# Denominator sums through DRAM, operand fills earlier in the queue, and the empty-row product after the fourth value product

### Which function is being tuned?

```python
q_bits = (np.einsum('bhsd,dk->bhsk', q, proj) > 0)
k_bits = (np.einsum('bhsd,dk->bhsk', k, proj) > 0)
mask = q_bucket[:, :, :, None] == k_bucket[:, :, None, :]
scores = np.where(mask, scale * np.matmul(q, k.transpose(0, 1, 3, 2)), -1000000000.0)
scores = scores - np.max(scores, axis=-1, keepdims=True)
attn = np.exp(scores)
attn = attn / (np.sum(attn, axis=-1, keepdims=True) + 1e-09)
x = np.matmul(attn, v)
...
h = x @ w_in                      # first MLP
g = np.maximum(h, 0.0) + alpha * np.minimum(h, 0.0)
x = g @ w_out
...
g = P / (Q + 1e-06)               # second MLP, P and Q polynomials of h
out = g @ w_out
```

### What does the change do?

The sums of each head, not their reciprocals, are stored (`store_sums`). Once a pair, both heads' sums are read back to 128 partitions of 2x6 (`turn_sums`), inverted there in one operation (`reciprocals`), stored (`store_rows`) and spread. In SyncE's queue `fill_a_hi` stands ahead of the store, `fill_stats` behind it, and `fill_a_pen` next. ScalarE makes `hi` behind chunk 1 and not behind chunk 4, and GpSimd makes `lo` right behind `pen`, with `normalise` and `x_low` last. `empty_rows` follows the product of chunk 3; the fills that waited for the end of a head (`s_head`) now wait for it (`s_rows`).

```diff
 def build_program(nc, qk, v, proj, w_in1, w_out1, alpha, w_in2, w_out2, a, b, consts, out):
+    den_dram = nc.dram_tensor("den_scratch", (PAIRS, 2, S), F32, kind="Internal").ap()
     rden_dram = nc.dram_tensor("rden_scratch", (PAIRS, 2, S), F32, kind="Internal").ap()
...
         x32, rden_bc = work[:, 0:S], work[:, S:2 * S]
+        den = sb_in(outer, "den", [P, 2, KC])
+        rden = sb_in(outer, "rden", [P, 2, KC])
         guard = sb_in(outer, "guard", [P, 1])
         s_sums = sem("s_sums")
-        s_rden = [sem(f"s_rden{u}") for u in range(2)]
-        s_rst = [sem(f"s_rst{u}") for u in range(2)]
+        s_dst = [sem(f"s_dst{u}") for u in range(2)]
+        s_den = sem("s_den")
+        s_rden = sem("s_rden")
+        s_rst = sem("s_rst")
         s_rbc = sem("s_rbc")
...
-        def store_rows(sp, u, j, row):
-            sp.wait_ge(s_rden[u], j + 1)
-            dst = rden_dram[bass.ds(j, 1)].rearrange("a u (n t) -> (a u n) t", n=4)[4 * u:4 * u + 4]
-            sp.dma_start(dst, row[0:P:QUARTER_ROWS]).then_inc(s_rst[u], 16)
+        def store_sums(sp, u, j, h, row):
+            sp.wait_ge(s_sums, h + 1)
+            dst = den_dram[bass.ds(j, 1)].rearrange("a u (n t) -> (a u n) t", n=4)[4 * u:4 * u + 4]
+            sp.dma_start(dst, row[0:P:QUARTER_ROWS]).then_inc(s_dst[u], 16)
+        def turn_sums(sp, j):
+            for u in range(2):
+                sp.wait_ge(s_dst[u], 16 * (j + 1))
+            if due(j):
+                sp.wait_ge(s_rden, j)
+            for u in (1, 0):
+                src = den_dram[bass.ds(j, 1)].rearrange("a u s -> (a u) s")[u:u + 1].rearrange("a (p c) -> (a p) c", c=KC)
+                sp.dma_start(den[:, u], src).then_inc(s_den, 16)
+        def store_rows(sp, j):
+            sp.wait_ge(s_rden, j + 1)
+            dst = rden_dram[bass.ds(j, 1)].rearrange("a u (p c) -> p (a u) c", c=KC)
+            sp.dma_start(dst, rden[:]).then_inc(s_rst, 16)
...
+            sp.wait_ge(s_rst, 16 * (j + 1))
             for u in range(2):
-                sp.wait_ge(s_rst[u], 16 * (j + 1))
-            for u in (1, 0):
                 src = rden_dram[bass.ds(j, 1)].rearrange("a u s -> (a u) s")[u:u + 1]
...
-        def reciprocal(dve, u, h, row):
-            dve.wait_ge(s_sums, h + 1)
-            dve.reciprocal(row, row).then_inc(s_rden[u], 1)
+        def reciprocals(dve, j):
+            dve.wait_ge(s_den, 32 * (j + 1))
+            if due(j):
+                dve.wait_ge(s_rst, 16 * j)
+            dve.reciprocal(rden[:], den[:]).then_inc(s_rden, 1)
...
             s_pv = sem("s_pv")
-            s_head = sem("s_head")
+            s_rows = sem("s_rows")
             s_evac = sem("s_evac")
...
                     if due(g - 1):
-                        sp.wait_ge(s_head, g - 1)
+                        sp.wait_ge(s_rows, g - 1)
                     sp.dma_start(q1[u][0:D].bitcast(F32), hi[u][0:D].bitcast(F32)).then_inc(s_b_in[u], 16)
...
                     if due(g - 1):
-                        sp.wait_ge(s_head, g - 1)
+                        sp.wait_ge(s_rows, g - 1)
                     dst = q2[slot][STAT_ROW:STAT_END].rearrange("n (c p) -> n c p", c=KC)
...
                         h = 2 * j + u
+                        first = isinstance(j, int) and j == 0
                         if left == 1 and u == 0:
                             stage_early(2)
-                        if left or u == 0:
-                            fill_stats(1 - u, j + u)
                         if left > 1:
...
                             load_v(u, j + 1)
-                        if isinstance(j, int) and j == 0:
+                        if first:
                             stage_early(u)
...
                             stage_early(3)
-                        if not (isinstance(h, int) and h == 0):
-                            store_rows(sp, 1 - u, j - 1 + u, den_row[1 - u][:])
+                        if first and u == 0:
+                            fill_stats(1 - u, j + u)
                         if left > 1 or (left == 1 and u == 0):
-                            fill_a(1 - u, j + 1 + u)
-                        if u == 0 and not (isinstance(j, int) and j == 0):
-                            spread(sp, j - 1)
+                            fill_a_hi(1 - u, h + 3)
+                        if not (first and u == 0):
+                            store_sums(sp, 1 - u, j - 1 + u, h - 1, den_row[1 - u][:])
+                        if (left or u == 0) and not (first and u == 0):
+                            fill_stats(1 - u, j + u)
+                        if left > 1 or (left == 1 and u == 0):
+                            fill_a_pen(1 - u, h + 3)
+                        if u == 0 and not first:
+                            turn_sums(sp, j - 1)
                         if left:
                             fill_b_hi(u, j + 1)
+                        if u == 0 and not first:
+                            store_rows(sp, j - 1)
                         if left:
                             fill_b_lo(u, j + 1)
+                        if u == 0 and not first:
+                            spread(sp, j - 1)
...
                         pe.wait_ge(s_vhi, h + 1)
+                        if isinstance(h, int) and h == 0:
+                            pe.wait_ge(s_first_sum, 1)
+                        if due(h):
+                            pe.wait_ge(s_evac, h)
                     for i in range(2):
                         m = pe.matmul(ps_o[OUT[i], 0, 0:HALF], v_use[slot][:, c], p[c][:, i * HALF:(i + 1) * HALF],
-                                      start=False, stop=(c == KC - 1))
-                    m.then_inc(s_head if c == KC - 1 else s_pv, 1)
+                                      start=(c == 0), stop=(c == KC - 1))
+                    m.then_inc(s_pv, 1)
...
-                    if isinstance(h, int) and h == 0:
-                        pe.wait_ge(s_first_sum, 1)
-                    else:
+                    if not (isinstance(h, int) and h == 0):
                         pe.wait_ge(s_a_free, turned(h))
-                    if due(h):
-                        pe.wait_ge(s_evac, h)
                     for i in range(2):
-                        pe.matmul(ps_o[:, 0, 0:HALF], v_sum[slot][:, (1 - i) * D:(1 - i) * D + P],
-                                  q2[slot][:, i * HALF:(i + 1) * HALF], start=(i == 0), stop=False)
+                        m = pe.matmul(ps_o[:, 0, 0:HALF], v_sum[slot][:, (1 - i) * D:(1 - i) * D + P],
+                                      q2[slot][:, i * HALF:(i + 1) * HALF], start=False, stop=False)
+                    m.then_inc(s_rows, 1)
...
                                     early_up(pe, u, c)
-                            if begin == 0:
-                                empty_rows(u, h)
-                                if not first:
-                                    sums(h - 1)
+                            if begin == 0 and not first:
+                                sums(h - 1)
                             for c in range(begin, begin + group):
                                 values(u, h, c, KC * h + c)
+                                if c == 3:
+                                    empty_rows(u, h)
                             for c in range(begin, begin + group):
...
                     if due(g - 1):
-                        act.wait_ge(s_head, g - 1)
+                        act.wait_ge(s_pv, KC * (g - 1))
                     nc.scalar.activation(v_use[u][:], v_raw[u][:], ACT.Copy).then_inc(s_vhi, 1)
...
                         act.wait_ge(s_add, KC // 2 * (h - 1) + c // 2 + 1)
-                        if c == KC - 1:
-                            act.wait_ge(s_head, h)
-                        else:
-                            act.wait_ge(s_pv, (KC - 1) * (h - 1) + c + 1)
+                        act.wait_ge(s_pv, KC * (h - 1) + c + 1)
                     nc.scalar.activation(halves(p[c][:]), ps_s[c % 2][:, :, 0:HALF], ACT.Exp, scale=float(D) ** -0.5).then_inc(s_exp, 1)
...
-                    act.wait_ge(s_head, h + 1)
+                    act.wait_ge(s_pv, KC * (h + 1))
                     for i in range(2):
...
                     if due(16 * jj):
-                        act.wait_ge(s_rst[u], 16 * jj)
+                        act.wait_ge(s_dst[u], 16 * jj)
                     sum_rows(den_row[u][:], h)
...
                                 sums_of(1 - u, j - 1 + u, h - 1)
+                            if c == (4 if first and u == 0 else 1) and (left > 1 or (left == 1 and u == 0)):
+                                split_qk(1 - u, j + 1 + u)
                             if c == 3 and not last:
                                 copy_v(1 - u, j + u)
-                            if c == 4 and (left > 1 or (left == 1 and u == 0)):
-                                split_qk(1 - u, j + 1 + u)
-                            if c == (2 if final else 3) and u == 1 and not first:
+                            if c == (2 if final else 5) and u == 1 and not first:
```

(20 more changed lines are left out.)

### What did one profiled run look like?

How to read it: one execution, slowest core, us unless ns; L and a number is a source line. 1 busy time by engine, 2 the same in 40 slices (tenths; PEclk the granted TensorE clock), 3 DMA queues, 4 the chain that set the end, 5 groups by cost and what they waited for, 6 DMA issues and landing times.

```text
span 846.3 us, 11668 instructions
## 1 busy us (share of the span) xinstructions
PE 802.2 (95%) x3820; PEld 589.4 (70%) x3820; DVE 558.6 (66%) x830; ACT 358.3 (42%) x588; POOL 269.7 (32%) x341
## 2 busy tenths in 40 slices
PE   8898888888888999999999999999999999999998
PEld 5455545454444667888888888888788888888886
DVE  6776676666666746544434344338988888888886
ACT  7343444434333541111201121116766676667664
POOL 7563443535355345970000017777000000000000
PEclk9999999988888999999999999999999999999999
DMA  4564464545444623420000003332000010001001
GB/s 127 146 179 130 111 156 110 129 112 135 119 131 119 149 72 117 119 81 1 0 1 1 13 0 100 92 95 75 1 2 1 0 50 2 0 1 50 2 1 50
DMA packets 29726, 58.75 MB, mean 69 GB/s; under 512 B 5420, under 2 KB 9300, under 8 KB 29684
## 3 DMA queue, kind: packets, MB, share of 16 engines
q1 hardware_dynamic: 29396, 58.16, 25.4%
q10 hardware_dynamic: 288, 0.04, 0.0%
HBM read 29.54 MB, written 3.19 MB: 39 GB/s over the span
## 4 chain that ended last, share of the span: by engine, by line
PE 82%; DVE 7%; DMA 4%; SPq 4%; issue 2%; ACT 0%; POOL 0%; DVEq 0%; ACTq 0%
PE acc L1311 29%; PE ps_h L1279 29%; PE ps_o L560 6%; PE ps_a L479 4%; DMA ka<-pen 3%; PE ps_s L534 3%; PE ps_s L539 3%; PE ps_o L584 3%; PE ps_a L475 2%; DVE den_row L124 2%; PE ps_o L573 1%; DVE row_max L980 1%; SPq L360 1%; SPq L112 1%; SPq L356 1%
## 5 line engine op out<-in xcount | busy, mean ns | idle before, releaser
L1344 ACT ACTIVATE g_hi<-num 128x512 fp32r<-128x512 f32 x96 | 59.9, 624 | 207.4 <-PE acc L1311 203.0
L1414 DVE TENSOR_TENSOR g_lo<-num,g_hi 128x512 fp32r<-128x512 f32 x96 | 70.7, 736 | 78.4 <-ACT g_hi L1344 77.9
L696 ACT ACTIVATE p<-ps_s 128x768 f32<-128x768 f32 x96 | 77.5, 810 | 98.1 <-PE ps_s L539 98.1
L980 DVE TENSOR_REDUCE row_max<-ps_a 128x1 f32<-128x384 f32 x180 | 90.9, 546 | 35.4 <-PE ps_a L479 33.6
L479 PE MATMUL ps_a<-ka,qa 76*128 76x384 f32 x180 | 63.3, 408 | 33.4 <-DMA ka<-pen 31.4
L1013 DVE TENSOR_TENSOR p_sum<-p 128x768 f32<-128x768 f32 x48 | 68.6, 1431 | 27.7 <-PE ps_o L584 27.2
L479 PEld LDWEIGHTS ps_a<-ka,qa 76*128 76x128 f32 x180 | 31.9, 196 | 68.9 <-issue 36.4
L1279 PE MATMUL ps_h<-x_hi,w_late_in_hi 128*128 128x512 f32 x288 | 78.9, 395 | 1.0 <-POOL w_late_in_lo L1243 1.0
L1279 PE MATMUL ps_h<-x_hi,w_late_in_lo 128*128 128x512 f32 x288 | 77.7, 392 | 0.0
L1279 PE MATMUL ps_h<-x_lo,w_late_in_hi 128*128 128x512 f32 x288 | 77.6, 391 | 0.0
L560 PE MATMUL ps_o<-p,v_use 128*64 128x384 f32 x384 | 73.7, 502 | 0.0
(11 more groups left out here) (167 smaller groups left out, 1584.0 us busy)
## 6 DMA issues: line engine op xcount, KB each, us to landing
stage<-in_w_in SPq DMA_DIRECT2D x26, 256.0 KB, 2.8
stage<-in_w_out SPq DMA_DIRECT2D x26, 256.0 KB, 2.8
raw<-in_qk SPq DMA_DIRECT2D x15, 384.0 KB, 3.2
q<-hi SPq DMA_DIRECT2D x30, 192.0 KB
k<-hi SPq DMA_DIRECT2D x30, 192.0 KB
v_raw<-in_v SPq DMA_DIRECT2D x16, 192.0 KB, 3.0
work<-rden_scratch SPq DMA_DIRECT2D x16, 192.0 KB, 3.4
out<-y SPq DMA_DIRECT2D x12, 256.0 KB, 2.5
```

The costliest lines, as they stand in the source:

```text
L696: nc.scalar.activation(halves(p[c][:]), ps_s[c % 2][:, :, 0:HALF], ACT.Exp, scale=float(D) ** -0.5).then_inc(s_exp, 1)
L980: dve.tensor_reduce(row_max[slot][:, i, c:c + 1], ps_a[:, i, 0:HALF], AX.X, ALU.max).then_inc(s_a_free, 1)
L1344: nc.scalar.activation(g_hi[f % 2][:], num[f % 4][:], ACT.Copy).then_inc(s_ghi, 1)
L1414: dve.tensor_tensor(g_lo[f % 2][:], num[f % 4][:], g_hi[f % 2][:], ALU.subtract).then_inc(s_glo, 1)
```

### How long did it take before?

| what | value |
|---|---|
| median of three runs | 853.35 us |
| the profiled execution, its own time | 848.33 us |
| its span in the profile | 846.3 us |
| busy TensorE / VectorE / ScalarE / GpSimd | 802.2 / 558.6 / 358.3 / 269.7 us |
| last evacuation of attention output (line 751) starts at | 315.1 us |
| TensorE busy of the 100 us from 300 to 400 (mostly the MLPs) | 99.03 us |
| TensorE busy, granted clock, 110 to 125 us | 12.16 of 15.00 us, 1.00 |
| TensorE busy, granted clock, 210.2 to 230.6 us | 17.63 of 20.40 us, 0.83 |
| VectorE busy, same stretch | 13.92 of 20.40 us |

### Faster or slower?

New time over old: 0.9567, so faster.

The changed kernel takes 806.37 us (median of 4 runs, 805.72 to 808.61); the kernel before takes 851.0 us (4 runs, 837.89 to 853.62). The ratio is 0.9567, 95% interval 0.9458 to 0.9676: 4.3% less.

What follows compares the result with a forecast made beforehand. The prediction took TensorE to set the time in attention, standing still for the penalty rows in nearly every head. Its terms, 31 + 12 - 8 - 2 = 33 us off 853, gave 820 us, 806 to 842 in 8 of 10 cases.

Steps and rivals of the forecast that it cites:

- The wait for `ka` goes away: In attention, TensorE's wait of 2.7 to 2.8 us in nearly every head for the penalty rows vanishes: 31 us gained.
- later row maxima: In SyncE's queue the row-maxima fill stands behind three more transfers, keeping TensorE about 0.5 us a head: 8 us lost.
- the MLP start: Behind attention, the MLP start waits for a longer chain through DRAM: 1 to 2 us lost, 2 in the sum.
- The clock holds: Without the standstill TensorE's clock mostly holds from 170 us on: about 2.1 us for each of six heads, 12 us gained.
- The queue and the late rounding are the two holds: SyncE's reciprocal wait and the rounding behind chunk 4 hold the fills; removing both lets a fill go some 6 us earlier.
- VectorE loses 1.34 us a head: VectorE does 1.34 us less a head; its 13.9 us of work would otherwise come near the shortened head.
- The other side: SyncE's in-order waits make lower-half fills and row maxima 3 us or more late a head, clock falls: 858 us; slower 0.05.

### Why was the prediction right, and where its reasons were not?

The forecast was 820 us (806 to 842), faster by over 1% at 0.86; the kernel takes 806.37 us against 851.0, ratio 0.9567 (0.9458 to 0.9676), 0.4 us inside the low edge of the range.

The main cause of the gain: in SyncE's queue the fills of `qa` and `ka` and the upper score operands no longer stand behind a wait for VectorE's 1.34 us reciprocal, and the rounding that feeds them comes sooner, so TensorE's standstill for `ka`, 31.4 us in 12 waits, is gone, and with it the half clock that followed it. The span fell by 42.3 us, 21.3 of idle and 21.0 of busy TensorE. With the standstill filled by idle matmuls, so that the clock held and no fill came sooner, the kernel before went from 853.3 to 838.9 us; the other 32.5 us, down to 806.4, came with the standstill itself.

- **The wait for `ka` goes away, 31 us.** Right: 31.4 us before, none after. What came in its place was put at 10 us (8 for later row maxima, 2 for the MLP start), and idle TensorE fell by 10.1 us less than the 31.4. The sum is right partly by luck, since its parts are others: the row maxima cost 4.8 us more than before (6.7 against 1.9), and 4.8 us for the small VectorE operation that frees a bank and 2.2 us for GpSimd's `mcols` were not foreseen. The end of attention came 43.2 us sooner and that of the kernel 42.3, so the MLP start cost 0.9 us; behind attention the two kernels without the sums through DRAM need 530.9 us, this one 532.1. By these terms a head would take 18.2 - 2.8 + 0.5 = 15.9 us, which is what nine heads average (143.0 / 9).
- **The clock holds, 12 us.** The mechanism was right, the size was off, and this is the mis-sized term of the sum. It counted 2.1 us in six heads from 170 us on. The trace of the kernel before has half clock behind nine of its twelve standstills, five from 170 us on and four before that, where heads took 19.4 to 19.7 us and not the 18.2 of full clock. TensorE's busy time fell 21.0 us. In the kernel with the idle matmuls the time fell by 14.3 us and the other matmuls were busy 17.5 us less, so most of the 21.0 is the clock; what the rest is stays open.
- **Why 806 and not 820.** Between the profiled executions the forecast gain of 33 us measured 42.3, and the 9 us are the clock's term. The other 5 us are the starting point: the median subtracted from was 853.35 us, the profiled execution took 848.33.
- **The queue and the late rounding are the two holds.** This step was incomplete, although the sum came out. With only those two removed from the kernel before it took 841.9 us (837.6 to 850.2), within the 837.9 to 857.1 us of the kernel before beside it (ratio 1.0015, interval 0.995 to 1.008); with the early rounding alone it took 863.4 us. The wait for `ka` became one of 27.6 us for the operation that frees a bank, behind ScalarE, which stood at the rounding until eight score-operand fills had landed, and these stood in the queue behind the reciprocal, its store's landing in DRAM (1.67 us) and the spreading. The wait for a head's reciprocal must come behind the score-operand fills too: where its store stands ahead of them the changed kernel, with a reciprocal a head again, takes 825.5 us, and behind them 803.6 us.
- **VectorE loses 1.34 us a head.** The prediction named this as a help, without a term in the sum, and it is hardly any: the same reciprocals, put back on VectorE without use, come to 808.6 us, 2.3 us more for 20 us of work. Nor are the sums through DRAM needed: with them left out and the store put last the kernel takes 803.6 us (0.9578, interval 0.9548 to 0.9608), the same by the ratios. With them the queue waits for VectorE once a pair, for an operation of 0.24 us; moving one line brings as much.
- **The empty-row product**, of which the prediction said nothing, lets the fills start behind chunk 3. Put back it costs 6.4 us with the sums through DRAM (812.8 us), which the intervals of the ratios do not part, and 17.7 us without them (821.3 against 803.6 us), which they do. Not all of that is later fills: with the product at its old place also the heads without a wait took 15.4 to 15.5 us and not 15.1. So the shares of the parts do not add up: what one is worth depends on the others.
- **The other side** (late lower halves and row maxima, 858 us) is real as a mechanism, in small: every second head is 1 to 2 us longer, and its chain goes through the pair's wait in the queue. It never came near 3 us a head, and the clock stayed at 1.00. The pair's wait is not all of it: with one reciprocal a head and the store last every second head is still 0.4 to 1.4 us longer, by the row maxima.

What stays open is the remaining 1 to 2 us in every second head. Issuing the row maxima's fill sooner (806.6 us), the lower halves sooner (810.0 us) and both (806.5 us) gave nothing: the wait for the row maxima stayed, or another took its place.

### What carries over to other kernels?

In a queue that waits in order, ask of each wait what stands behind it and who waits for the last of that, not only for the first: here removing the visible wait alone moved it to the next fills (841.9 us), and 803.6 to 806.4 us came only when the wait for a head's reciprocal and the one for its landing in DRAM stood behind the fills, or came once in two heads and short, and the fills could start before the head's end. Put the issue that waits longest and is needed last (here a reciprocal's store and its spreading) at the end of the round, before making its operation shorter. Look also at what a semaphore counts: here a rounding waited for eight copies of which four read its tile. Where a short standstill comes back in each round, look at the granted clock behind it: here it cost 14 us beside 31 us of waits.

### What did the runs show of the hardware?

- In the kernel before the granted clock fell to half behind nine of TensorE's twelve standstills, all nine of 2.7 to 2.9 us: at once from 173 us on (1.00 us for two matmuls of 76x384, against 0.61), and at 153 us a little later (0.61 us at first, then at 156.3 us 1.01 against 0.62 for two matmuls of `empty_rows`). Behind one of 2.84 us at 115 us, one of 2.5 and one of 1.2 us it stayed at full. The same program took 837.3 us where its mean granted clock was 0.987 and 857.1 us where it was 0.956. The section "HAM oscillation — how this bites in real kernels" of "TensorE: Matmul & The Clock Gate" in the Trainium skill tells of the same pattern, a wait for a DMA in each round, and the rate halved behind it; these traces agree that it recurs, at waits of 2.7 to 2.9 us.
- The time from the issue of a small copy to its landing was 2.3 us for `ka<-pen` in the eleven heads of the kernel before where TensorE waited for it from 74 to 273 us, and 2.6 to 5.1 us for `q<-stats` in the changed kernel and its variants, where large loads had been issued ahead in the same queue; that the loads are the reason is not shown. A store of reciprocals took 1.7 to 2.0 us to land in DRAM (four rows of 192, by the chains) and 1.6 to 2.2 us in the changed kernel (12 in each of 128 partitions), in one variant up to 3.5. The Trainium skill, "DMA: Bandwidth & Descriptors", section "Anatomy of one DMA — SWDGE (gpsimd) path", gives about 2 us as the fixed part of a transfer, most of it the receipt of the write; it says so for another path than SyncE's, and the `ka<-pen` copies and the stores here come near it.
